# First expert weights loaded in quarter pieces, and attention's element-wise work done for two heads at once

### What does this kernel compute?

```python
# attention, for each chunk of 32 queries
scores = scale * np.matmul(q_c, k_full.transpose(0, 1, 3, 2))
scores = scores - np.max(scores, axis=-1, keepdims=True)
a = np.exp(scores)
a = a / (np.sum(a, axis=-1, keepdims=True) + 1e-09)
out[:, :, c_start:c_end] = np.matmul(a, v_full)
# experts: x is 3072 x 512; w1 is 8 x 512 x 1024, w2 is 8 x 1024 x 512
logits = x @ phi
d = np.exp(logits - logits.max(0, keepdims=True)); d /= d.sum(0, keepdims=True) + 1e-09
slot_input = (d.T @ x).reshape(E, S_per_e, D)
h = np.maximum(slot_input[e] @ w1[e], 0.0)      # for each expert e
slot_out[e] = h @ w2[e]
c = np.exp(logits - logits.max(1, keepdims=True)); c /= c.sum(1, keepdims=True) + 1e-09
x = c @ slot_out.reshape(n_slots, D)
# last block: w_in is 512 x 2048, w_out is 2048 x 512
r = np.maximum(x @ w_in, 0.0)
y = (s * (r * r) + b) @ w_out
```

### What was edited?

The parts of `w1` are laid out so that any run of columns of one expert pair can be loaded, in pieces of 256 KB (64 in all). Four pieces are issued ahead of the third `qk`; three go with each of the next 14 units; the last 18 are issued behind the last `v`. In attention, the maximum, the subtraction, the exponential and the three operations that normalise take both heads in one operation each, on PSUM tensors that span two banks; the exponential of a unit is therefore ahead of the `xT` copies in ScalarE's order as a whole.

```diff
+    W1_STEP = 512
+    W1_PARTS = w1.shape[2] // W1_STEP
...
-        bank = [ctx.enter_context(nc.psum_tensor(f"bank{i}", [P, 512], F32)) for i in range(8)]
+        pair = [ctx.enter_context(nc.psum_tensor(f"pair{i}", [P, 2, 512], F32)) for i in range(4)]
+        bank = [pair[i // 2][:, i % 2] for i in range(8)]
...
+        def up_pieces(first, last):
+
+            parts = [(i, max(first - i * W1_PARTS, 0), min(last - i * W1_PARTS, W1_PARTS)) for i in range(EXP // 2)]
+            return [p for p in parts if p[1] < p[2]]
+
+        AHEAD, EACH = 4, 3
+        ends = [AHEAD + EACH * n for n in range(UNITS - NV + 1)]
+        while ends[-1] < EXP // 2 * W1_PARTS:
+            ends.append(min(ends[-1] // 4 * 4 + 4, EXP // 2 * W1_PARTS))
+        UPS = list(zip([0] + ends, ends))
+        up_count = [sum(p[0] == i for u in UPS for p in up_pieces(*u)) for i in range(EXP // 2)]
...
-            def load_up(i):
-
-                sp.dma_start(ring[:, i // 4, i % 4 * 2048:(i % 4 + 1) * 2048], w1[i // 4, i % 4]
-                             ).then_inc(w1_loaded[i // 4], 16)
+            def load_up(first, last):
+
+                for i, a, b in up_pieces(first, last):
+                    sp.dma_start(ring[:, i, a * W1_STEP:b * W1_STEP], w1[i, :, a * W1_STEP:b * W1_STEP]
+                                 ).then_inc(w1_loaded[i], 16)
...
+            load_up(*UPS[0])
             load_qk(NQ)
             for n in range(UNITS):
                 if n + NQ + 1 < UNITS:
                     load_qk(n + NQ + 1)
-                load_up(n)
+                if n + NV < UNITS:
+                    load_up(*UPS[n + 1])
                 if n + NV < UNITS:
                     load_values(n + NV)
 
+            for first_last in UPS[UNITS - NV + 1:]:
+                load_up(*first_last)
             sp.wait_ge(scores_made, 2 * UNITS)
...
-            def exps(n, a):
-                act.wait_ge(shifted, 2 * n + a + 1)
-                part = prob[:, :, a * WIN:(a + 1) * WIN]
-                nc.scalar.activation(part, part, ACT.Exp, scale=SCALE).then_inc(probs_ready, 1)
+            def exps(n):
+                act.wait_ge(shifted, n + 1)
+                nc.scalar.activation(prob[:], prob[:], ACT.Exp, scale=SCALE).then_inc(probs_ready, 2)
...
                 if n + 1 < UNITS:
-                    exps(n + 1, 0)
+                    exps(n + 1)
                 if n >= 1:
                     xT_copy(n - 1, 0)
                 if 1 <= n < UNITS:
                     xT_copy(n - 1, 1)
-                if n + 1 < UNITS:
-                    exps(n + 1, 1)
...
-                sv = bank[SB[a]][:, 0:NT * WIN].rearrange("p (t c) -> p t c", c=WIN)
+                sv = pair[SB[0] // 2][:, :, 0:NT * WIN].rearrange("p a (t c) -> p a t c", c=WIN)
                 dve.wait_ge(scores_made, 2 * n + 2)
-                nc.vector.tensor_reduce(smax[:, a], sv, X, ALU.max).then_inc(max_ready, 1)
-                dve.wait_ge(max_ready, 2 * n + a + 1)
-                nc.vector.tensor_tensor(prob[:, :, a * WIN:(a + 1) * WIN], sv,
-                                        smax[:, a].unsqueeze(2).to_broadcast([P, NT, WIN]), ALU.subtract
+                nc.vector.tensor_reduce(smax[:], sv, X, ALU.max).then_inc(max_ready, 1)
+                dve.wait_ge(max_ready, n + 1)
+                nc.vector.tensor_tensor(prob[:].rearrange("p t (a c) -> p a t c", a=2), sv,
+                                        smax[:].unsqueeze(3).to_broadcast([P, 2, NT, WIN]), ALU.subtract
                                         ).then_inc(shifted, 1)
...
+                nc.vector.tensor_scalar(osum[:], ov[:, :, :, D], EPS, None, ALU.add).then_inc(osum_ready, 1)
+                dve.wait_ge(osum_ready, 2 * n + 1)
+                nc.vector.reciprocal(orec[:], osum[:]).then_inc(osum_ready, 1)
+                dve.wait_ge(osum_ready, 2 * n + 2)
+                nc.vector.tensor_tensor(own(n).rearrange("p t (a c) -> p a t c", a=2), ov[:, :, :, 0:D],
+                                        orec[:].unsqueeze(3).to_broadcast([P, 2, NT, D]), ALU.mult
+                                        ).then_inc(x_ready, 2)
...
-                pe.wait_ge(w1_loaded[i], 64)
+                pe.wait_ge(w1_loaded[i], 16 * up_count[i])
...
-    up = w1.reshape(exp // 2, 2, fk, P, nf, 512).transpose(0, 1, 4, 3, 2, 5).reshape(exp // 2, 2 * nf, P, fk * 512)
+    up = w1.reshape(exp // 2, 2, fk, P, nf, 512).transpose(0, 3, 1, 4, 2, 5).reshape(exp // 2, P, 2 * nf * fk * 512)
```

More of the change, by code:

```diff
@@ L351, in _ @@
             act.wait_ge(stats_set, 2)
-            exps(0, 0)
-            exps(0, 1)
+            exps(0)
             for n in range(UNITS + 1):
@@ L432, in _, with softmax @@
         def _(dve):
-            def softmax(n, a):
-                sv = bank[SB[a]][:, 0:NT * WIN].rearrange("p (t c) -> p t c", c=WIN)
+            def softmax(n):
+                sv = pair[SB[0] // 2][:, :, 0:NT * WIN].rearrange("p a (t c) -> p a t c", c=WIN)
                 dve.wait_ge(scores_made, 2 * n + 2)
-                nc.vector.tensor_reduce(smax[:, a], sv, X, ALU.max).then_inc(max_ready, 1)
-                dve.wait_ge(max_ready, 2 * n + a + 1)
-                nc.vector.tensor_tensor(prob[:, :, a * WIN:(a + 1) * WIN], sv,
-                                        smax[:, a].unsqueeze(2).to_broadcast([P, NT, WIN]), ALU.subtract
+                nc.vector.tensor_reduce(smax[:], sv, X, ALU.max).then_inc(max_ready, 1)
+                dve.wait_ge(max_ready, n + 1)
+                nc.vector.tensor_tensor(prob[:].rearrange("p t (a c) -> p a t c", a=2), sv,
+                                        smax[:].unsqueeze(3).to_broadcast([P, 2, NT, WIN]), ALU.subtract
@@ L441, in softmax, with normalise @@
                                         ).then_inc(shifted, 1)
-            def normalise(n, a):
-                ov = bank[OB[a]][:, 0:NT * VC].rearrange("p (t c) -> p t c", c=VC)
+            def normalise(n):
+                ov = pair[OB[0] // 2][:, :, 0:NT * VC].rearrange("p a (t c) -> p a t c", c=VC)
                 dve.wait_ge(attn_made, 2 * n + 2)
-                if a == 0 and n >= 1:
+                if n >= 1:
                     dve.wait_ge(xt_made, 2 * n)
-                if a == 0 and n >= 2:
+                if n >= 2:
@@ L530, in _ @@
             nc.vector.memset(orec[:, 1], 0.0).then_inc(comb_lo, 2)
-            softmax(0, 0)
-            softmax(0, 1)
+            softmax(0)
             for n in range(UNITS + 1):
@@ L541, in _ @@
                 if n + 1 < UNITS:
-                    softmax(n + 1, 0)
-                    softmax(n + 1, 1)
+                    softmax(n + 1)
                 if u == 1 and b >= 0:
@@ L547, in _ @@
                 if n < UNITS:
-                    normalise(n, 0)
-                    normalise(n, 1)
+                    normalise(n)
                 if u == 2 and b >= 0:
```

### What does the profiler show before the change?

One profiled execution on the slowest core, in us unless ns is written; L12 is line 12 of the kernel. 1 busy time (PEld: TensorE's weight loads), 2 busy tenths in 40 slices (PEclk: granted clock), 3 DMA queues, 4 the chain that ended last, 5 costly groups with the idle time before them and its releaser, 6 DMA issues.

```text
span 476.4 us, 12214 instructions
## 1 busy us (share of the span) xinstructions
PE 432.9 (91%) x5151; PEld 324.0 (68%) x5151; DVE 261.7 (55%) x502; ACT 199.6 (42%) x365; POOL 2.8 (1%) x14
## 2 busy tenths in 40 slices
PE   2687788878999859999799999999999999999996
PEld 2555565656633327888588888888888888888885
DVE  2367777867521058886644464446444644464443
ACT  2256464646221137555334444444444444444441
POOL 2000000000000000000000000000000000000000
PEclk9899999999999887999999999999999999999999
DMA  7889999999889990000200020002000200020002
GB/s 290 310 335 418 419 417 418 419 420 429 354 329 422 422 410 6 2 1 1 89 0 1 0 89 0 0 0 88 0 0 0 88 0 0 0 87 2 0 1 88
DMA packets 13508, 75.71 MB, mean 159 GB/s; under 512 B 2224, under 2 KB 2224, under 8 KB 9392
## 3 DMA queue, kind: packets, MB, share of 16 engines
q1 hardware_dynamic: 13488, 75.44, 39.1%
HBM read 69.14 MB, written 6.29 MB: 158 GB/s over the span
## 4 chain that ended last, share of the span: by engine, by line
PE 79%; DMA 12%; DVE 4%; issue 3%; ACT 2%; SPq 0%; DVEq 0%; ACTq 0%
PE bank L961 19%; PE bank L962 19%; PE bank L963 19%; DMA v_win<-in_v 7%; PE bank L952 5%; DMA ring<-in_w_in 4%; PE bank L886 3%; PE bank L726 3%; PE bank L709 2%; PE bank L740 2%; PE bank L718 2%; PE bank L910 2%; PE bank L834 1%; DMA qkT<-in_qk 1%; PE bank L771 1%
## 5 line engine op out<-in xcount | busy, mean ns | idle before, releaser
L961 PE MATMUL bank<-wo_hi,g_hi 128*128 128x512 f32 x384 | 152.4, 397 | 3.3 <-DVE y_out L664 2.5
L962 PE MATMUL bank<-wo_lo,g_hi 128*128 128x512 f32 x384 | 151.8, 395 | 0.0
L963 PE MATMUL bank<-wo_hi,g_lo 128*128 128x512 f32 x384 | 150.7, 393 | 0.0
L648 DVE TENSOR_TENSOR sqr<-relu 128x512 f32<-128x512 f32 x96 | 66.4, 692 | 107.6 <-ACT relu L408 107.3
L408 ACT ACTIVATE relu<-bank 128x512 f32<-128x512 f32 x96 | 57.4, 598 | 159.2 <-PE bank L952 155.4
L961 PEld LDWEIGHTS bank<-wo_hi,g_hi 128*128 128x128 f32 x384 | 72.6, 189 | 21.5 <-DVE y_out L664 3.2
L963 PEld LDWEIGHTS bank<-wo_hi,g_lo 128*128 128x128 f32 x384 | 72.7, 189 | 16.7
L962 PEld LDWEIGHTS bank<-wo_lo,g_hi 128*128 128x128 f32 x384 | 72.7, 189 | 16.2
L652 DVE TENSOR_TENSOR g_lo<-sqr,g_hi 128x512 fp32r<-128x512 f32 x96 | 66.6, 693 | 4.1
L411 ACT ACTIVATE g_hi<-relu 128x512 fp32r<-128x512 f32 x96 | 61.0, 635 | 3.1
L952 PE MATMUL bank<-comb,wh 128*128 (+1 forms) x96 | 39.3, 412 | 2.7 <-DVE wh L631 2.5
(11 more groups left out here) (110 smaller groups left out, 300.3 us busy)
## 6 DMA issues: line engine op xcount, KB each, us to landing
ring<-in_w SPq DMA_DIRECT2D x16, 1024.0 KB, 10.9
qkT<-in_qk SPq DMA_DIRECT2D x16, 876.0 KB, 8.6
v_win<-in_v SPq DMA_DIRECT2D x16, 780.0 KB, 10.7
ring<-in_w SPq DMA_DIRECT2D x5, 2048.0 KB, 13.5
w_first<-in_w SPq DMA_DIRECT2D x3, 2048.0 KB, 13.3
out<-y_out SPq DMA_DIRECT2D x24, 256.0 KB, 2.1
ring<-in_w_out SPq DMA_DIRECT2D x4, 1024.0 KB, 19.9
ring<-in_w_in SPq DMA_DIRECT2D x4, 1024.0 KB, 14.8
```

The lines of the kernel that those rows point to most:

```text
L648: nc.vector.tensor_tensor(sqr[:, f % 2], relu[:, f % 2], relu[:, f % 2], ALU.mult).then_inc(sqr_ready, 1)
L961: nc.tensor.matmul(bank[t][:], g_hi[:, f % 4, cols], wo_hi[:, f], start=(f == 0), stop=False)
L962: nc.tensor.matmul(bank[t][:], g_hi[:, f % 4, cols], wo_lo[:, f], start=False, stop=False)
L963: last = nc.tensor.matmul(bank[t][:], g_lo[:, f % 4, cols], wo_hi[:, f], start=False, stop=(f == KF - 1))
```

### How long did it take before?

| quantity | before |
|---|---|
| median of three runs | 477.08 us (475.95 to 477.8) |
| the profiled execution, its own time | 478.18 us |
| its span in the trace | 476.4 us |
| TensorE busy | 432.9 us (91%) |
| VectorE busy | 261.7 us (55%) |
| ScalarE busy | 199.6 us (42%) |
| read from HBM | 69.14 MB |
| granted TensorE clock, mean | 0.981 |

### What was predicted before the run?

The prediction took DMA transfers to bound attention and the w_in landing. The last values load about 5 us earlier, less 1.8 us, gave a 3.2 us gain: 473.8 us, range 471.0 to 478.0.

### What happened to the run time?

The kernel now needs 2.1% more time.

The kernel became slower: 487.85 us (median of four, 484.58 to 489.35) against 477.44 us for the kernel before in the same session; the ratio is 1.021, 95% interval 1.0174 to 1.0247. The profiled execution took 489.35 us, with a span of 487.5 us, at a mean granted clock of 0.964.

What follows compares the result with a forecast made beforehand.

Steps and rivals of the forecast that it cites:

- the bound of attention: Attention stage: DMA transfers set the pace, at a share of 1.01 and 417 GB/s.
- The sum: Landing of w_in after attention: last values load about 5 us earlier, so a gain of 3.2 us.
- the rule: Landing of w_in: earlier by the last values load's lead minus 1.8 us, at most 4.4 us.
- the hole behind attention: Idle DMA between w2 loads issued up to 116 us and at 132.32 us: 4.4 us lost, filled by moved w1 pieces.
- the term for the copies that wait for the whole exponential: Attention: xT copies, 0.77 us, wait for the whole exponential; net loss 0.5 us for each of three batches.
- the saved fixed cost: Attention: one wide operation in place of a pair saves some 0.1 to 0.2 us a pair, an estimate.
- The other side: Attention keeps its old pace, holes move into it, w_in lands 1.8 us later: 479 us; chance of slower 0.12.

### Why was the prediction wrong?

**The cause.** The change put one exponential for both heads ahead of the `xT` copies in ScalarE's order. The logits on TensorE wait for those copies, the transposes of the probabilities follow the logits in TensorE's order, and the next scores follow the transposes. So both heads' maximum, subtraction and exponential, 2.88 us with their gaps, came to stand in a loop that had held only the first head's, 1.71 us. The loop grew from 5.19 to 6.29 us in the first unit of a batch. Moving the copies ahead of the exponential, with nothing else undone, took the kernel from 487.85 to 474.44 us, 0.7% below the kernel before; that order alone, in the kernel before, cost 1.1%. TensorE's clock is not the cause: with the wide operations alone the granted clock was 1.00 in every stretch from 36 to 155 us, and the batches took 27.4 us all the same.

**What bounds the stage.** The prediction took the transfers as the bound of attention. That held for the kernel before (DMA share 1.01), and not for the kernel after (0.91 at 62 to 75 us, 335 in place of 417 GB/s). With fewer bytes a unit the transfers need about 5.9 us (2424 KB at 419 GB/s), and the loop of 6.29 us passed them; the router's part of each batch comes on top.

**The sum.** Moving 2.62 MB behind the last values load was said to shift the landing of `w_in` by s - 1.8 us, where s is by how much that load is issued earlier. With the loads alone s was 6.2 us and `w_in` landed 4.6 us earlier (4.4 by the rule), with the hole behind attention filled (the stretch in which transfers ran short while a `w2` load waited for room); with the copies first s was 4.6 us and the landing 2.5 us earlier (2.8), the hole filled too. There the step was right. In the kernel after s was -8.7 us and the landing 10.1 us later, where the rule makes 10.5; but this agreement is luck. Its hole is not filled (317 and 221 GB/s at 138 to 146 us; (102 + 198) x 4 / 419 = 2.9 us lost), and `w_in` landed 40.7 us after the `w2` load that waits for room was issued at 142.38 us, as it did before (132.32 to 172.98 us). There the landing followed the compute ahead of that load, 10.1 us late, and not the bytes.

**The step that failed** is the term for the copies that wait for the whole exponential: "a loss of 0.5 us for each of three batches", net of the saved fixed cost, which left s at about 5 us. Measured, s was -8.7 us. The loss was named and mis-sized in two ways. In one unit, the copies wait not only for the exponential of both heads (0.84 in place of 0.52 us) but also for the maximum and the subtraction of both (0.97 in place of 0.57 us each), with the gaps 2.88 - 1.71 = 1.17 us. And it was charged once a batch, where the chain of the kernel before happened to run through the copies. With the loads alone changed, the four units of a batch took 5.19, 5.24, 8.15 and 5.24 us, 23.82 together; with the wide operations alone 6.30, 6.41, 8.47 and 6.27 us, 27.45 together. So the loss is 1.0 to 1.2 us in three units and 0.3 us in the one with the router's sums, 3.6 us a batch in place of 0.5. In the profiled kernel after a batch took 28.3 us (68.70 to 97.03 us), the rest of it beside a lower granted clock.

The kernel before could have hidden part of such a loss: its loads made a batch 26.3 us long (61.84 to 88.11 us), 2.4 us over the loop's 23.8. The change took that slack away, since the smaller loads need 23.7 us. So the batch of the loop, router's unit included, was the number to compare with the loads; the short turn of 5.19 us beside 5.9 us shows a slack that the batch does not have.

**The other side.** The strongest way to a slower time was put at 479 us, with attention at its old pace. The direction was named and given too little weight; attention did not keep its old pace but became slower, from 6.58 to 7.09 us a unit in the traces.

**The saved fixed cost**, put at 0.1 to 0.2 us a pair of operations, was sized rightly: VectorE is 9.1 us less busy, 0.57 us a unit over five pairs, about 0.11 us a pair. It did not shorten the path: from the start of the maximum to the `xT` copies the wide operations took 2.88 us, and narrow ones in the same order 2.76 us (97.72 to 100.48 us). The Trainium skill, "Perfetto Trace Analysis", section "Optimizing Scalar/DVE Operations", says that larger operations can help where the engine is saturated, and that breaking them up may help where it is not but leaves other engines idle. This case agrees in part: VectorE was busy 55% of the span before, and 52% after, with TensorE waiting behind its results; but the time came back with the operations left whole, by moving the copies.

**What is not settled.** The trace of the kernel after is also 3.0 us late at unit 3 already (33.10 against 30.10 us), with a granted clock of 0.70 and 0.50 at 24 to 32 us. The kernel with the wide operations alone reached that point at 29.28 us, so these alone do not cost the 3 us. With the copies first, which has the same loads and the same wide operations, it came at 32.46 us with the granted clock at 1.00; with the loads alone at 30.91 us, and with the order alone at 31.55 us. So some of the lateness shows in other kernels too, and its cause is open. With the loads alone, the profiled pair differs by 4.6 us of span and the timed runs by 2.9 us of median (ratio 0.9952, interval 0.9927 to 0.9977).

### What carries over to other kernels?

Before joining two operations, follow what stands behind them in the same engine's order and ask whether it returns to their own input: a joined operation releases its first half only with its last, and in a loop that delay is paid in every turn. When a change takes load off the engine that binds, work out the period of the next loop from the rows, over a whole batch with its long unit, and compare it with the new pace; slack before the change is not slack after it. When a joined operation costs time, try the order around it first: here moving two copies ahead of it kept the join and won 13 us.

### What did the runs show of the hardware?

The granted clock of TensorE fell inside attention in the profiled execution of the kernel after, which the trace of the kernel before shows nowhere between 36 and 155 us. The busy time of the kernel after by stretch:

```profile
48.00:50.00 2.00, 0.63 (x6) 0.15 (x6) 1.00 (x2) 2.00 (x4) 0.00 (x0) 0.88 0.99 380
50.00:52.00 2.00, 2.00 (x30) 1.39 (x34) 0.58 (x2) 0.68 (x3) 0.00 (x0) 0.50 1.01 385
52.00:54.00 2.00, 2.00 (x104) 1.74 (x88) 0.68 (x1) 1.26 (x5) 0.00 (x0) 0.77 0.86 349
```

TensorE was busy for 0.63 of 2 us, waiting for the `xT` copies; the clock then stood at 0.50, the 1.2 GHz level, and the logits that followed took 0.98 instead of 0.63 us, the scores 1.47 instead of 1.11 us. From the start of unit 3 to that of unit 15 this execution took 85.1 us, and that of the wide operations alone 82.3 us; the 2.8 us lie in the four units around this fall and two more like it (66 to 70 and 80 to 84 us). That the wait made the clock fall is not shown: with the wide operations alone and the same waits, every stretch from 36 to 155 us shows 1.00.

With `w1` loaded in runs of 6 KB a row, 768 KB at a time, the transfers of attention moved 414 to 417 GB/s between 49 and 101 us, against 417 to 420 GB/s with the 1 MB loads: the finer pieces cost 1% of the rate at most.
